# Attention probabilities turned by VectorE instead of TensorE, with splits moved to ScalarE, in a fused attention and MLP kernel

### What does this kernel compute?

```python
B, H, S, D = 4, 8, 576, 64
scores = scale * q @ k.T                       # mask: 0 <= rel < 32, or rel < 128 and rel % 4 == 0
attn = exp(scores - max) / (sum + 1e-9)
x = (attn @ v) -> [2304, 512]
h = x @ w_in                                   # 512 x 2048
x1 = maximum(0.01 * h, h) @ w_out              # 2048 x 512
c = (x1 @ w1) * (x1 @ w2)                      # 512 x 1024 each
out = (c @ w3) @ w_last                        # 1024 x 1024, 1024 x 512
```

### What was edited?

The probabilities of batches 1 to 3 are transposed by VectorE, in twelve blocks of 32x32 (four heads at a time) from SBUF to SBUF, two slots after the scores; TensorE's transposes stay in the prologue. In the slots ScalarE makes the high parts of the weights. The splits of q and k run three slots ahead of the scores instead of two, and those of v follow the scores (ScalarE one slot, GpSimd two slots behind). In the prologue w_3 is read in another order, the second half of w_last is loaded a step later, v and q, k are loaded before it, GpSimd makes v's low part first, and a mask is made two steps later.

```diff
@@ -117,7 +117,7 @@
 
 PRE_STEPS = GROUPS + 2
 STORE_LAG = 4
-WC_BLOCKS = [(0, 0), (1, 0), (0, 1), (1, 1)] + [(c, h) for c in range(2, CF) for h in range(2)]
+WC_BLOCKS = [(c, h) for h in range(2) for c in range(BANKS)] + [(c, h) for c in range(BANKS, CF) for h in range(2)]
 WC_QUARTERS = [(p, k) for p in range(2 * CF) for k in range(4)]
 
 
@@ -152,10 +152,10 @@
         return []
     if i < 0:
         return [("ring", 0), ("m", 0), ("qk", 0), ("m", 1), ("v", 0), ("m", 2), ("m", 3), ("ring", 1), ("qk", 1)]
-    w_out2 = {0: (4, 5, 6, 7)}.get(i, ())
-    ring = range(blocks_by(i - 1) if i else 2, blocks_by(i))
-    attn = [("v", i + 1), ("qk", i + 2)]
-    return [*(("m", k) for k in w_out2), *(("ring", p) for p in ring), *(x for x in attn if x[1] < GROUPS)]
+    w_out2 = {1: (4, 5, 6, 7)}.get(i, ())
+    ring = [("ring", p) for p in range(blocks_by(i - 1) if i else 2, blocks_by(i))]
+    attn = [x for x in (("v", i + 1), ("qk", i + 2)) if x[1] < GROUPS]
+    return [*ring[:1], *attn, *(("m", k) for k in w_out2), *ring[1:]]
 
 
 def fused_kernel(nc, attn_qk, attn_v, w_in, w_out, w_1, w_2, w_3, w_last, w_c, out):
@@ -198,6 +198,7 @@
         v_hi = sb("v_hi", [TK, 2, 2 * P], F32R)
         v_lo = sb("v_lo", [TK, 2, 2 * P], F32R)
         probs = sb("probs", [TQ, 2, 4, TK], F32)
+        pt_raw = sb("pt_raw", [TK, 4, TQ], F32)
         pt_hi = sb("pt_hi", [TK, 4, TQ], F32R)
         pt_lo = sb("pt_lo", [TK, 4, TQ], F32R)
         stats = sb("stats", [TQ, 2, 4, 4], F32)
@@ -215,6 +216,7 @@
         qk_landed = [sem(f"qk_landed{i}") for i in range(ATTN_RAW)]
         v_landed = [sem(f"v_landed{i}") for i in range(ATTN_RAW)]
         stored = [sem(f"stored{i}") for i in range(TMP)]
+        first_hi_made = sem("first_hi_made")
         w_hi_made, w_lo_made, block_used = sem("w_hi_made"), sem("w_lo_made"), sem("block_used")
         consts, late_consts = sem("consts"), sem("late_consts")
         qk_hi_made, q_lo_made, k_lo_made = sem("qk_hi_made"), sem("q_lo_made"), sem("k_lo_made")
@@ -393,7 +395,10 @@
 
             def low_ring(count, slot, raw_slot):
 
-                pool.wait_ge(w_hi_made, count)
+                if count <= LEAD:
+                    pool.wait_ge(first_hi_made, count)
+                else:
+                    pool.wait_ge(w_hi_made, count - LEAD)
                 pool.tensor_tensor(w_lo[:, slot, :], w_raw[:, raw_slot, :], w_hi[:, slot, :].bitcast(F32),
                                    ALU.subtract).then_inc(w_lo_made, 1)
 
@@ -416,24 +421,28 @@
                                    qk_hi[:, t, QCOLS:QCOLS + KCOLS].bitcast(F32), ALU.subtract).then_inc(k_lo_made, 1)
 
             for i in range(-1, PRE_STEPS):
+                if 0 <= i < GROUPS:
+                    low_v(0, i)
                 for kind, x in pre_items(i):
                     if kind == "qk":
                         low_k(0, x)
                         low_q(0, x)
-                if 0 <= i < GROUPS:
-                    low_v(0, i)
-                if i == 0:
+                if i == 2:
                     crossing_mask()
                 for s in range(splits_by(i - 1), splits_by(i)):
                     low_ring(splits(0, s), s % RING, s % RAW)
 
             for n in range(B * SLOTS):
-                for b, g in groups_at(0, n + 2):
-                    low_k(b, g)
-                    low_q(b, g)
-                    low_v(b, g)
+                for group in groups_at(0, n + 3):
+                    low_k(*group)
+                    low_q(*group)
+                for group in groups_at(0, n - 2):
+                    low_v(*group)
                 if n + LEAD < B * SLOTS:
                     low_ring(n + LEAD + 1, (n + LEAD) % RING, (n + LEAD) % RAW)
+
+        def turned_probs(b):
+            return pt_raw[:] if b else turn_ps[0:TK, 0:4 * TQ].rearrange("p (n i) -> p n i", n=4)
 
         def x_pieces(x, e, g):
 
@@ -455,13 +464,7 @@
             def high_first(s):
 
                 dve.wait_ge(w_landed[s % RAW], 16 * (PRE_BLOCKS // RAW + 1))
-                dve.tensor_copy(w_hi[:, s, :], w_raw[:, s % RAW, :]).then_inc(w_hi_made, 1)
-
-            def high_ring(n):
-
-                dve.wait_ge(w_landed[n % RAW], 16 * ((PRE_BLOCKS + n) // RAW + 1))
-                dve.wait_ge(block_used, PRE_BLOCKS + n - RING + 1)
-                dve.tensor_copy(w_hi[:, n % RING, :], w_raw[:, n % RAW, :]).then_inc(w_hi_made, 1)
+                dve.tensor_copy(w_hi[:, s, :], w_raw[:, s % RAW, :]).then_inc(first_hi_made, 1)
 
             def mask_and_max(b, g):
                 c, m, t = g // SEGS, g % SEGS, g % 2
@@ -493,10 +496,15 @@
                 dve.tensor_tensor(probs[:, t], probs[:, t], stats[:, t, 3, :].unsqueeze(2).to_broadcast([TQ, 4, TK]),
                                   ALU.mult).then_inc(normed, 1)
 
+            def turn(b, g):
+                for k0 in range(0, TK, 32):
+                    for q0 in range(0, TQ, 32):
+                        last = dve.transpose(pt_raw[k0:k0 + 32, :, q0:q0 + 32], probs[q0:q0 + 32, g % 2, :, k0:k0 + 32])
+                last.then_inc(turned, 1)
+
             def low_pt(b, g):
                 dve.wait_ge(pt_hi_made, groups(b, g))
-                dve.tensor_tensor(pt_lo[:], turn_ps[0:TK, 0:4 * TQ].rearrange("p (n i) -> p n i", n=4),
-                                  pt_hi[:].bitcast(F32), ALU.subtract).then_inc(pt_lo_made, 1)
+                dve.tensor_tensor(pt_lo[:], turned_probs(b), pt_hi[:].bitcast(F32), ALU.subtract).then_inc(pt_lo_made, 1)
 
             def low_x(b, g):
                 dve.wait_ge(x_hi_made, groups(b, g))
@@ -597,12 +605,13 @@
                     mask_and_max(*group)
                 for group in groups_at(1, n):
                     low_pt(*group)
-                if n + LEAD < B * SLOTS:
-                    high_ring(n + LEAD)
                 for group in groups_at(2, n):
                     low_x(*group)
                 for group in groups_at(0, n - 1):
                     normalise(*group)
+                for b1, g in groups_at(0, n - 2):
+                    dve.wait_ge(normed, groups(b1, g))
+                    turn(b1, g)
                 if stage2 == "h":
                     low_g(b2, i2)
                     if b2 == B - 1:
@@ -622,6 +631,12 @@
             def copy(dst, src):
                 return act.activation(dst, src, ACT.Copy)
 
+            def high_ring(n):
+
+                act.wait_ge(w_landed[n % RAW], 16 * ((PRE_BLOCKS + n) // RAW + 1))
+                act.wait_ge(block_used, PRE_BLOCKS + n - RING + 1)
+                copy(w_hi[:, n % RING, :], w_raw[:, n % RAW, :]).then_inc(w_hi_made, 1)
+
             def high_qk(b, g):
                 t = g % 2
                 raw = g % ATTN_RAW
@@ -649,7 +664,7 @@
                 act.wait_ge(turned, groups(b, g))
                 if not at_start(b, g, 1):
                     act.wait_ge(pv_done, groups(b, g - 1))
-                copy(pt_hi[:], turn_ps[0:TK, 0:4 * TQ].rearrange("p (n i) -> p n i", n=4)).then_inc(pt_hi_made, 1)
+                copy(pt_hi[:], turned_probs(b)).then_inc(pt_hi_made, 1)
 
             def high_x(b, g):
                 act.wait_ge(pv_done, groups(b, g))
@@ -777,6 +792,8 @@
                         rest_evacuate(stage, i)
                 for group in groups_at(1, n):
                     high_pt(*group)
+                if n + LEAD < B * SLOTS:
+                    high_ring(n + LEAD)
                 for group in groups_at(2, n):
                     high_x(*group)
                 if stage2 == "h":
@@ -789,8 +806,9 @@
                         rest_high_c(i)
                 for group in groups_at(0, n):
                     exp(*group)
-                for group in groups_at(0, n + 2):
+                for group in groups_at(0, n + 3):
                     high_qk(*group)
+                for group in groups_at(0, n - 1):
                     high_v(*group)
                 for rest_b in REST_X_AT.get(n, ()):
                     copy_rest_x(rest_b)
@@ -926,8 +944,6 @@
             for n in range(B * SLOTS):
                 for group in groups_at(2, n):
                     values(*group)
-                for group in groups_at(1, n):
-                    turn(*group)
                 for group in groups_at(0, n):
                     scores(*group)
                 mlp_block(n // SLOTS, n % SLOTS)
```

### What does the profiler show before the change?

One profiled execution on the slowest core, in us unless ns is written; L12 is line 12 of the kernel. 1 busy time (PEld: TensorE's weight loads), 2 busy tenths in 40 slices (PEclk: granted clock), 3 DMA queues, 4 the chain that ended last, 5 costly groups with the idle time before them and its releaser, 6 DMA issues.

```text
span 849.3 us, 12099 instructions
## 1 busy us (share of the span) xinstructions
PE 830.6 (98%) x4160; PEld 680.0 (80%) x4160; DVE 545.2 (64%) x964; ACT 349.4 (41%) x969; POOL 484.8 (57%) x384
## 2 busy tenths in 40 slices
PE   7899999999999999999999999999999999999998
PEld 2555787888888878888888788888888888888887
DVE  2689468778973687879825787899278831145620
ACT  2686345445642454455524534555234410022211
POOL 3655558776774677877646787777433343233320
PEclk9999999999999999999999999999999999999999
DMA  9673654444434445544344455543512222212001
GB/s 251 186 197 116 186 144 124 139 136 132 132 112 131 118 126 166 140 128 127 112 125 125 127 139 151 142 131 97 151 51 65 69 66 75 63 50 76 1 19 56
DMA packets 59004, 99.36 MB, mean 117 GB/s; under 512 B 8768, under 2 KB 19008, under 8 KB 58944
## 3 DMA queue, kind: packets, MB, share of 16 engines
q1 hardware_dynamic: 54528, 93.87, 39.2%
q10 hardware_dynamic: 4416, 4.72, 1.6%
HBM read 91.75 MB, written 6.82 MB: 116 GB/s over the span
## 4 chain that ended last, share of the span: by engine, by line
PE 85%; DVE 5%; ACT 3%; POOL 2%; issue 1%; DMA 1%; SPq 1%; ACTq 0%; POOLq 0%
PE unit_ps L884 66%; PE score_ps L907 5%; PE o_ps L833 3%; PE unit_ps L846 3%; PE o_ps L907 2%; PE turn_ps L907 2%; PE score_ps L812 2%; PE turn_ps L820 1%; DMA qk_raw<-attn_qk 1%; POOL qk_hi L408 1%; POOL qk_hi L415 1%; ACT probs L644 1%; DVE probs L481 1%; DVE stats L484 1%; DVE probs L478 1%
## 5 line engine op out<-in xcount | busy, mean ns | idle before, releaser
L397 POOL TENSOR_TENSOR w_lo<-w_raw,w_hi 128x512 fp32r<-128x512 f32 x224 | 325.8, 1464 | 263.9 <-DVE w_hi L464 256.1
L884 PE MATMUL unit_ps<-x_hi,w_hi 128*128 128x512 f32 x512 | 200.9, 392 | 0.0
L884 PE MATMUL unit_ps<-x_lo,w_hi 128*128 128x512 f32 x512 | 200.2, 391 | 0.0
L884 PE MATMUL unit_ps<-x_hi,w_lo 128*128 128x512 f32 x512 | 199.4, 389 | 0.0
L884 PE MATMUL unit_ps<-g_hi,w_hi 128*128 128x512 f32 x384 | 151.3, 394 | 0.0
L884 PE MATMUL unit_ps<-g_lo,w_hi 128*128 128x512 f32 x384 | 150.5, 392 | 0.0
L884 PE MATMUL unit_ps<-g_hi,w_lo 128*128 128x512 f32 x384 | 149.6, 390 | 0.0
L464 DVE CAST w_hi<-w_raw 128x512 fp32r<-128x512 f32 x218 | 116.3, 547 | 36.8 <-PE unit_ps L884 14.0
L884 PEld LDWEIGHTS unit_ps<-x_hi,w_lo 128*128 128x128 f32 x512 | 96.2, 188 | 20.8
L884 PEld LDWEIGHTS unit_ps<-x_hi,w_hi 128*128 128x128 f32 x512 | 96.3, 188 | 18.4 <-issue 0.2
L884 PEld LDWEIGHTS unit_ps<-x_lo,w_hi 128*128 128x128 f32 x512 | 96.3, 188 | 17.8 <-issue 0.2
(11 more groups left out here) (105 smaller groups left out, 1240.4 us busy)
## 6 DMA issues: line engine op xcount, KB each, us to landing
w_raw<-w SPq DMA_DIRECT2D x80, 256.0 KB, 2.9
qk_raw<-attn_qk SPq DMA_DIRECT2D x96, 208.0 KB, 4.0
w_raw<-w_in SPq DMA_DIRECT2D x64, 256.0 KB, 2.7
w_raw<-w_out SPq DMA_DIRECT2D x64, 256.0 KB, 2.7
w_raw<-w_c SPq DMA_DIRECT2D x32, 256.0 KB, 2.7
v_raw<-attn_v SPq DMA_DIRECT2D x48, 128.0 KB, 3.8
out_t<-tmp ACTq DMA_DIRECT2D x16, 256.0 KB, 3.1
m_raw<-w_last SPq DMA_DIRECT2D x8, 256.0 KB, 7.5
```

The lines of the kernel that those rows point to most:

```text
L397: pool.tensor_tensor(w_lo[:, slot, :], w_raw[:, raw_slot, :], w_hi[:, slot, :].bitcast(F32), ALU.subtract).then_inc(w_lo_made, 1)
L884: last = pe.matmul(unit_ps[u % BANKS][:], w[:, s % RING, cols], m[:, k0 + k, 0:MAIN], start=first and k == 0 and n == 0, stop=final and k ...
```

### How long did it take before?

| | us |
|---|---|
| median of 3 runs (range) | 849.51 (849.17 to 850.98) |
| profiled execution, its span | 851.33, 849.3 |
| busy over the span: TensorE, VectorE, ScalarE, GpSimd | 830.6, 545.2, 349.4, 484.8 |
| busy in 0 to 70 us: the same four | 60.9, 40.6, 42.1, 35.8 |
| busy in 120 to 240 us: the same four | 118.2, 100.0, 62.0, 91.0 |
| busy in 385 to 415 us (late in batch 1), VectorE | 28.0 of 30 |

### What was expected?

TensorE, busy for 98% of the span, was taken to set the pace. From 849.5 us: minus 10 (transposes), 4.5 (waits of scores), 2.6 (prologue), plus 3 (VectorE) gave 835 us, range 826 to 853.

### Faster or slower?

New time over old: 1.0953, so slower.

The changed kernel takes 930.67 us (median of four runs, 930.11 to 931.54) against 849.34 us: a ratio of 1.0953, 95% interval 1.093 to 1.0976. It is 81 us slower. The profiled execution took 930.28 us, its span is 928.4.

The account below looks back on a forecast made before the run.

Parts of the forecast that it names:

- VectorE would run over a little late in a batch: Late in a batch VectorE, already busy for 28.0 of 30 us, gets the transposes and runs over; 3 us charged in all.
- two slots of slack before the product with v: Before the values, about two slots of slack absorb most of VectorE's overrun, leaving a charge of 3 us in all.
- The turn's size: Twelve transposes of 128 elements a group on VectorE: 2.1 to 3.9 us by two measured operations, estimated at 2.7.
- The strongest way to the other side: Transposes cost 326 ns or more, VectorE lags in half the groups, TensorE waits for probabilities' low parts: about 861 us; slower 0.22.
- The prologue: In the prologue TensorE's 2.6 us wait for the low part of v ends, as GpSimd makes it first.
- The waits of the scores for GpSimd: Outside the prologue scores wait 5.3 us for q's low part; q, k one slot earlier should save 4.5 us.
- TensorE's 10 us for the transposes: In batches 1 to 3, removing four transposes from each of 36 groups saves 0.28 us each, together 10 us.
- ScalarE has room for the casts: In the slots ScalarE takes three casts a group, having room at 62 us busy of 120; no cost charged.

### Why was the prediction wrong?

The main cause of the loss is the turn on VectorE, 3.77 us a group in the middle of a chain that passes back and forth between VectorE and ScalarE. With the turn back on TensorE and everything else of the change kept, the kernel takes 841.9 us instead of 930.7; before the change it took 849. So the turn costs 89 us, and the rest of the change gains 7. From one group's mask to the next the changed kernel takes 12.5 us on average over a batch, and 9.7 with the turn on TensorE.

The prediction said that VectorE would run over a little late in a batch, that two slots of slack before the product with v would absorb most of it, and charged 3 us in all. This is the step that failed. It weighed VectorE's busy time against TensorE's, as if idle time of VectorE could be used. But VectorE, busy for 91 of 120 us in the attention stretch, could not use it: its list is in order, the low part of x stood ahead of the turn and waited for ScalarE, and ScalarE's list is in order too and stood for 4.6 to 4.8 us at the split of the turned probabilities. The two engines took turns. A circle of low part of x, turn, mask, exponentials, splits and casts, high part of x takes 11.7 us in the trace, where TensorE needs about 9.4 for three slots with a group (36 matmuls 0.228 us apart, and 1.2 for scores and values). Slack ahead of a deadline hides a latency that occurs once; it doesn't hide a period that is too long, because the delay of one group is handed on to the next. Two edits of order alone show the circle: the high part of x ahead of one 0.6 us cast on ScalarE gave 16.5 us, and the turn ahead of the low part of x on VectorE gave 38 us. More slack didn't help: with the product with v two slots later it hardly waited (1.3 us), and the kernels took 929.5 and 1007.2 us, with the low part of x and normalising both in the circle.

VectorE's load was the second part. In the kernel with the turn ahead of the low part of x, 892.8 us, a shorter circle through the exponentials is left. Leaving half of the exponentials out took 11.5 us off, where a pure circle would have given 28. In the first seven of a batch's eleven steps from group to group nearly the whole 0.78 us a group came back; in the last four, late in the a/b stage, next to nothing did, as VectorE works there without a gap in every second step (12.25 us from mask to mask). The turn's size was underestimated: 2.7 us a group was forecast, 225 ns a transpose, and a transpose takes 302 ns, near the upper bound, 326 ns, that the prediction took from an operation of 96 elements.

The strongest way to the other side asked for transposes of 326 ns or more and for TensorE waiting for the probabilities' low parts. The wait came, 50.7 us in the trace; the condition nearly did, at 302 ns. It was priced at 861 us, because it counted VectorE's excess work and not the time in which VectorE waits for ScalarE.

The terms of the gain:
- The prologue: 2.6 us were forecast. TensorE's first product with the low part of g, the activations between the h and x1 stages, begins at 130.6 us instead of 135.8, so about 5 us came, and came with the change as a whole.
- The waits of the scores for GpSimd, 5.3 us before: forecast to end. With the turn on TensorE they do (0.2 us); with the turn on VectorE they grow to 11.7 us, since ScalarE, which splits q and k first, is late.
- TensorE's 10 us for the transposes: they are out of its stream, but an engine that waits gains nothing from having less to do.
- ScalarE has room for the casts: true by busy time, and true in the run without the turn. With the turn on VectorE two of those casts lay in the circle, and taking one of them out gave the 16.5 us; all casts back on VectorE cost 10 us more.

TensorE's granted clock is not the main cause: with the turn ahead of the low part of x its mean was 0.992, and 44 of the 81 us of loss were still there. In the changed kernel the mean was 0.972, against 0.998 before; in the stretch from 120 to 240 us, where TensorE stands still now and then, it fell from 1.00 to 0.94 of full speed (2.4 GHz), and the matmuls with the activations' high parts took 407 to 411 ns on average instead of 393. With the turn on TensorE, and so without the waits, the clock is 0.999. Had TensorE set the pace throughout, 928.4 x (0.998 - 0.972) = 24 us would be the clock's (an estimate, and an upper bound); what it really cost was not measured.

### What carries over to other kernels?

Before work is moved from the bottleneck to an engine with idle time, follow the moved operation through the in-order lists of the engines that it waits for and that wait for it, and add up the circle from one group to the same point of the next; it has to be shorter than the bottleneck's own period, and busy shares don't show that. Put the operation where its inputs are long done, so that it is not queued behind a wait for the engine that waits for it. Twelve small instructions are priced by the nearest short row of the same engine, fixed cost included, not by the elements alone.

### What did the runs show of the hardware?

A 32x32-block transpose of 128 float32 elements per lane took 302 ns (290 to 307 in 432 of them), also beside GpSimd's subtractions (the turn from 170.93 to 174.70 us, with GpSimd at work from 169.79). The normalising product of two SBUF tiles, 96x512, took 0.69 us in the changed kernel where GpSimd was idle when it began, and 1.53 us beside GpSimd's subtractions in the kernel with the turn behind the next mask. An operation of 4 elements took 174 ns, so by these two (different operations, so an estimate) 124 more elements cost 128 ns, 1.03 ns each; the twelve in a row stood 316 ns apart, some 180 ns of it a fixed cost. The Trainium skill (Vector Engine (DVE) Microarchitecture Reference, 5.2 Measured stream behaviour on trn2) gives 1.04 ns per column and about 75 ns an instruction after queue overlap: the slope agrees with the trace, the fixed cost here was more than double. The Trainium skill (VectorE: DVE Perf Modes, The TRN2 errata) says that many small tiles pay the fixed latency each; this trace agrees, with over 2 us of the 3.77 us of a turn.
